# Keys by token made by VectorE block transposes and transfers in a linear-attention kernel with two feed-forward stages

### What does this kernel compute?

```python
# attention: B, H, S, D = 4, 8, 768, 48
f = 1.0 / (1.0 + np.exp(-f_logit))
for t in range(S):
    state = f[:, :, t, :, None] * state + np.einsum('bhd,bhe->bhde', k[:, :, t], v[:, :, t])
    y[:, :, t] = np.einsum('bhd,bhde->bhe', q[:, :, t], state)
# x: the heads side by side, [4, 768, 384]
h = x.transpose(0, 2, 1) @ U @ V                    # low rank (32) mix over the sequence
u = x + h.transpose(0, 2, 1)
x = u + np.maximum(u @ w_ch1, 0.0) @ w_ch2          # 384 -> 1536 -> 384
h = np.maximum(x @ w_in, 0.0)                       # 384 -> 1024
gate = 1.0 / (1.0 + np.exp(-conv3(h)))              # three taps along the sequence
out = h * gate @ w_out                              # 1024 -> 384
```

### What was edited?

For the near duos, T no longer runs on TensorE and ScalarE. VectorE transposes the keys in blocks of 32 by 32 (reading every fourth element) into near_p, and four transfers on SyncE's queue put the blocks where U reads them, in pieces of 128 bytes (64 bytes where a head's 48 features end). So that blocks of 32 partitions are whole, rows 112 to 127 of the key and query buffers are filled once, and the close-score products run over 128 rows. U stands one slot later behind T (two slots in the first feed-forward stage), Y with it; in the third duo of a batch both keep their slots. The close sums (near_sums to near_parts) go by four transfers for a duo, not sixteen. GpSimd's first gating of the keys waits for the product of queries and keys and for the gates, not for the gated queries.

```diff
@@ -86,9 +86,9 @@
 
 
 
-STEP_AT = {EVEN: -1, 0: 0, 1: 1, 2: 3, 3: 4, 4: 5, 5: 6, T: 7, U: 8, Y: 10}
-LATER = {(0, 0): {st: 1 for st in STEPS}, (0, 1): {st: 1 for st in STEPS}, (0, 2): {EVEN: 1, 0: 1, 1: 1, Y: -1},
-         (1, 2): {Y: -1}, (2, 2): {Y: -1}}
+STEP_AT = {EVEN: -1, 0: 0, 1: 1, 2: 3, 3: 4, 4: 5, 5: 6, T: 7, U: 9, Y: 11}
+LATER = {(0, 0): {st: 1 for st in STEPS}, (0, 1): {st: 1 for st in STEPS}, (0, 2): {EVEN: 1, 0: 1, 1: 1, U: -1, Y: -2},
+         (1, 2): {U: -1, Y: -2}, (2, 2): {U: -1, Y: -2}}
 
 
 def schedule():
...
@@ -207,7 +207,7 @@
 GATED_AT = numbered(lambda t: t[0] == "att" and t[2] < LEVELS and t[2] != 0 and not (t[1] < EARLY_K and t[2] == EVEN))
 PAIRED_AT = numbered(lambda t: t[0] == "att" and t[2] in (EVEN, 1))
 MERGED_AT = numbered(lambda t: t[0] == "att" and 2 <= t[2] < LEVELS)
-T_AT = numbered(lambda t: t[0] == "att" and t[2] == T)
+T_AT = numbered(lambda t: t[0] == "att" and t[2] == T and t[1] < DUOS)
 U_AT = numbered(lambda t: t[0] == "att" and t[2] == U)
 Y_AT = numbered(lambda t: t[0] == "att" and t[2] == Y)
 
...
@@ -465,6 +465,7 @@
         gates_begun, selves_begun, k_begun = sem("gates_begun"), sem("selves_begun"), sem("k_begun")
         merged_ready = sem("merged_ready")
         turned, k_end_ready = sem("turned"), sem("k_end_ready")
+        k_padded, k_turned_ready, k_end_moved = sem("k_padded"), sem("k_turned_ready"), sem("k_end_moved")
         update_done, decay_done, state_ready = sem("update_done"), sem("decay_done"), sem("state_ready")
         carried, y_done = sem("carried"), sem("y_done")
         x_copied, x_copied_last = sem("x_copied"), sem("x_copied_last")
...
@@ -496,11 +497,15 @@
 
         def near_moves(n):
 
-            return 16 * 4 * NEAR * near_duos(n)
+            return 16 * 4 * near_duos(n)
 
         def fours(ap):
 
             return ap.rearrange("p (n four) -> p four n", four=4)
+
+        def k_end_moves(n):
+
+            return 16 * 4 * (n - DUOS + 1)
 
         def self_products(n):
 
...
@@ -569,6 +574,14 @@
                     sp.wait_ge(cleared_k, 2 * n + 2)
                 else:
                     sp.wait_ge(update_done, updates(set_before(n)))
+                if n == DUOS:
+                    sp.dma_start(k_t[0][PR:P, :].rearrange("d (u t) -> d u t", u=2),
+                                 kT[0, 0:2, 0, 0:P - PR].rearrange("u d t -> d u t")).then_inc(k_padded, 16)
+                    sp.wait_ge(near_cleared, 1)
+                    sp.wait_ge(y_done, outputs(0))
+                    for buffer in (q_t[0], q_t[DUOS]):
+                        for g in range(GROUPS):
+                            sp.dma_start(buffer[PR:P, P * g:P * (g + 1)], near_sums[PR:P].rearrange("p c g -> p (c g)")).then_inc(k_padded, 16)
                 b, j = n // DUOS, n % DUOS
                 for par in range(1 if n < DUOS else 2):
                     sp.dma_start(k_t[set_of(n)][C * par:C * par + D, :].rearrange("d (u t) -> d u t", u=2),
...
@@ -607,11 +620,20 @@
                 sp.wait_ge(near_summed, near_step(n, NEAR_STEPS - 1))
                 if n > DUOS:
                     sp.wait_ge(near_added, near_duos(n - 1))
-                for i in range(NEAR):
-                    for part in range(4):
-                        sp.dma_start(near_parts[i::NEAR, part, :, :].rearrange("p j g -> p (j g)"),
-                                     near_sums[C // 2 * part:C // 2 * (part + 1), NEAR * i:NEAR * (i + 1), :].rearrange(
-                                         "p j g -> p (j g)")).then_inc(near_moved, 16)
+                for part in range(4):
+                    sp.dma_start(near_parts[:, part, :, :].rearrange("p j g -> p (j g)"),
+                                 near_sums[C // 2 * part:C // 2 * (part + 1), :, :].rearrange(
+                                     "p c g -> p (c g)")).then_inc(near_moved, 16)
+
+            def move_k_end(n):
+
+                sp.wait_ge(k_turned_ready, n - DUOS + 1)
+                for part in range(4):
+                    width = C // 2 if part % 2 == 0 else D - C // 2
+                    sp.dma_start(
+                        k_end_of(n).rearrange("p (g par d) -> p g par d", par=2, d=D)[:, :, part // 2, C // 2 * (part % 2):C // 2 * (part % 2) + width],
+                        near_p[C // 2 * part:C // 2 * (part + 1), :].rearrange(
+                            "p (x d) -> p x d", d=C // 2)[:, :, 0:width]).then_inc(k_end_moved, 16)
 
             def piece(i):
                 name, t, c, w = PIECES[i]
...
@@ -676,6 +698,8 @@
                         load_q(DUOS)
                 elif kind == "att" and task[1] >= DUOS:
                     n, st = task[1] + 1, task[2]
+                    if st == T:
+                        move_k_end(task[1])
                     if st == 2:
                         move_near(task[1])
                     if n == DUOS + 1 and st == 0:
...
@@ -760,6 +784,8 @@
                                                moving, start=True, stop=True, skip_group_check=True)
                     mm.then_inc(level_done, 1)
                 elif st == T:
+                    if n >= DUOS:
+                        return
                     if n == 0:
                         pe.wait_ge(padded, 5)
                     pe.wait_ge(k_ready, gated(n, LEVELS - 1))
...
@@ -771,7 +797,11 @@
                                            skip_group_check=True)
                     mm.then_inc(turned, 1)
                 elif st == U:
-                    pe.wait_ge(k_end_ready, turns(n))
+                    if n < DUOS:
+                        pe.wait_ge(k_end_ready, turns(n))
+                    else:
+                        pe.wait_ge(k_end_moved, k_end_moves(n))
+                        pe.wait_ge(last_taken, 2 * last_levels(n))
                     pe.wait_ge(loaded_v[i], 16 * set_use(n))
                     for u in range(2):
                         for r in range(PAIRS):
...
@@ -1317,10 +1349,12 @@
                     dve.wait_ge(loaded_q[q_of(n)], 32 * q_use(n))
                     dve.wait_ge(loaded_k[i], 32 * set_use(n))
                     if n == DUOS:
-                        dve.wait_ge(near_cleared, 2)
+                        dve.wait_ge(near_cleared, 1)
+                        dve.wait_ge(k_padded, 16 * 17)
                     else:
-                        dve.wait_ge(near_summed, near_step(n - 1, NEAR_STEPS - 1))
-                    nc.vector.tensor_tensor(near_p[0:PR, :].rearrange("p (four n) -> p four n", four=4), fours(q), fours(k),
+                        dve.wait_ge(k_end_moved, k_end_moves(n - 1))
+                    nc.vector.tensor_tensor(near_p[:].rearrange("p (four n) -> p four n", four=4),
+                                            fours(q_t[q_of(n)][:]), fours(k_t[i][:]),
                                             ALU.mult).then_inc(selves_ready, 1)
                     dve.wait_ge(gates_ready, n + 1)
                     dve.wait_ge(selves_ready, selves(n))
...
@@ -1414,6 +1448,16 @@
                         pairs = products(gates[i], blocks[i], st).rearrange("p (n two) -> p n two", two=2)
                         nc.vector.tensor_tensor(products(gates[i], blocks[i], st + 1), pairs[:, :, 0], pairs[:, :, 1],
                                                 ALU.mult).then_inc(merged_ready, 1)
+                elif st == T and n >= DUOS:
+                    if n == DUOS:
+                        dve.wait_ge(k_padded, 16 * 17)
+                    else:
+                        dve.wait_ge(k_end_moved, k_end_moves(n - 1))
+                    dve.wait_ge(level_done, levels(n, LEVELS - 1))
+                    dve.wait_ge(k_ready, gated(n, LEVELS - 1))
+                    dve.wait_ge(near_summed, near_step(n, NEAR_STEPS - 1))
+                    nc.vector.transpose(near_p[:].rearrange("p (q g i) -> p q g i", q=4, i=C // 2),
+                                        k_t[i][:].rearrange("p (g i q) -> p q g i", q=4, i=C // 2)).then_inc(k_turned_ready, 1)
                 elif st == T and n == DUOS - 1:
                     dve.wait_ge(vstack_hi, 1)
                     lo = slice(RANK, 2 * RANK)
...
@@ -1554,10 +1598,8 @@
                     pool.wait_ge(state_ready, states(n, chunks(n) - 1))
                 if (n, st) == (DUOS - 1, T):
                     pool.wait_ge(k_ready, gated(n, LEVELS - 1))
-                    nc.gpsimd.memset(near_p[96:P, :], 0.0).then_inc(near_cleared, 1)
+                    nc.gpsimd.memset(near_sums[:], 0.0).then_inc(near_cleared, 1)
                     pool.wait_ge(near_cleared, 1)
-                    nc.gpsimd.memset(near_sums[:], 0.0).then_inc(near_cleared, 1)
-                    pool.wait_ge(near_cleared, 2)
                 if near(n) and st == 0:
                     make_near(n, 0)
                 if st == 0 or st >= LEVELS:
...
@@ -1569,7 +1611,8 @@
                     pool.wait_ge(gates_ready, n + 1)
                 elif st == 0:
 
-                    pool.wait_ge(q_ready, scaled(n, EVEN))
```

(12 more changed lines are left out.)

### What does the profiler show before the change?

How to read it: one execution, slowest core, us unless ns; L and a number is a source line. 1 busy time by engine, 2 the same in 40 slices (tenths; PEclk the granted TensorE clock), 3 DMA queues, 4 the chain that set the end, 5 groups by cost and what they waited for, 6 DMA issues and landing times.

```text
span 701.8 us, 20327 instructions
## 1 busy us (share of the span) xinstructions
PE 661.1 (94%) x8860; PEld 626.9 (89%) x8860; DVE 433.7 (62%) x720; ACT 285.0 (41%) x580; POOL 323.1 (46%) x262
## 2 busy tenths in 40 slices
PE   3898988789999999999999999999999999999998
PEld 2786887779899899989989899989989999999997
DVE  6987675577587865556577866556487551221654
ACT  2145614323267542212267642213267641121764
POOL 6573955674673364272663455263563220030432
PEclk9999998989999999999999999999999999999999
DMA  8431624412201220210200210211000100000010
GB/s 191 115 93 40 159 62 143 117 39 69 70 6 35 69 60 4 69 28 25 68 7 35 70 58 6 69 26 25 25 6 1 36 34 1 1 1 1 0 35 35
DMA packets 29897, 33.94 MB, mean 48 GB/s; under 512 B 10768, under 2 KB 22800, under 8 KB 29808
## 3 DMA queue, kind: packets, MB, share of 16 engines
q1 hardware_dynamic: 28592, 30.67, 16.5%
q10 hardware_dynamic: 1216, 1.97, 1.1%
HBM read 27.31 MB, written 4.72 MB: 46 GB/s over the span
## 4 chain that ended last, share of the span: by engine, by line
PE 73%; POOL 11%; DVE 9%; issue 4%; DMA 1%; ACT 1%; SPq 0%; POOLq 0%; DVEq 0%; ACTq 0%
PE acc L910 6%; PE hb L891 5%; PE hb L892 5%; PE hb L893 5%; PE acc L950 5%; PE acc L911 5%; PE acc L915 5%; PE att L759 5%; PE acc L958 5%; PE acc L951 5%; POOL near_p L1602 4%; PE hb L930 4%; PE hb L932 4%; PE hb L931 4%; POOL k_t L1585 2%
## 5 line engine op out<-in xcount | busy, mean ns | idle before, releaser
L1103 ACT ACTIVATE r_hi<-hb 128x386 fp32r<-128x386 f32 (+1 forms) x96 | 47.2, 492 | 224.1 <-PE hb L893 224.0
L1481 DVE SCALAR_TENSOR_TENSOR r_lo<-hb,r_hi 128x386 fp32r<-128x386 f32 (+1 forms) x96 | 53.0, 552 | 130.0 <-ACT r_hi L1103 129.9
L1639 POOL TENSOR_TENSOR r_lo<-conv,r_hi 128x384 fp32r<-128x384 f32 x64 | 65.2, 1018 | 130.9 <-ACT r_hi L1118 130.9
L910 PE MATMUL acc<-r_hi,w_ch_hi 128*128 128x386 f32 (+1 forms) x288 | 103.1, 358 | 6.9 <-DVE x L1489 6.9
L1585 POOL TENSOR_TENSOR k_t<-k_t,blocks 112x512 f32<-112x512 f32 x60 | 82.5, 1377 | 56.0 <-PE att L759 46.7
L1506 DVE SCALAR_TENSOR_TENSOR conv<-hb,convw,conv 128x384 f32<-128x384 f32 x128 | 78.9, 616 | 32.8 <-ACT conv L1135 30.0
L911 PE MATMUL acc<-r_hi,w_ch_lo 128*128 128x386 f32 (+1 forms) x288 | 98.4, 342 | 0.0
L891 PE MATMUL hb<-u_hi,w_ch_hi 128*128 128x386 f32 (+1 forms) x288 | 98.2, 341 | 0.0
L892 PE MATMUL hb<-u_hi,w_ch_lo 128*128 128x386 f32 (+1 forms) x288 | 97.6, 339 | 0.0
L893 PE MATMUL hb<-u_lo,w_ch_hi 128*128 128x386 f32 (+1 forms) x288 | 97.1, 337 | 0.0
L950 PE MATMUL acc<-w_out_hi,r_hi 128*128 128x384 f32 x191 | 66.9, 350 | 0.9 <-DVE ostage L1489 0.9
(11 more groups left out here) (185 smaller groups left out, 1378.1 us busy)
## 6 DMA issues: line engine op xcount, KB each, us to landing
v_p<-in_vn_dram SPq DMA_DIRECT2D x12, 384.0 KB, 3.7
out_dram<-ostage SPq DMA_DIRECT2D x23, 192.0 KB, 2.0
gates<-in_fT_dram SPq DMA_DIRECT2D x20, 192.0 KB, 3.5
q_t<-in_qT_dram SPq DMA_DIRECT2D x20, 192.0 KB, 3.6
k_t<-in_kT_dram SPq DMA_DIRECT2D x20, 192.0 KB, 3.4
ostage<-in_w_ch_dram SPq DMA_DIRECT2D x14, 192.0 KB, 3.3
near_parts<-near_sums SPq DMA_DIRECT2D x144, 4.0 KB, 1.7
conv<-in_w_ch_dram SPq DMA_DIRECT2D x10, 192.0 KB, 2.7
```

The lines of the kernel that those rows point to most:

```text
L910: pe.matmul(o, wh[:, j, ws], r_hi[:, s, 0:width], start=(j == 0), stop=False)
```

### How fast was the old version?

| | before |
|---|---|
| time, median of 3 runs | 704.08 us (703.86 to 706.73) |
| the profiled execution: its time, its span | 703.58 us, 701.8 us |
| TensorE (PE) busy | 661.1 us, 94% |
| VectorE (DVE) busy | 433.7 us, 62% |
| ScalarE (ACT) busy | 285.0 us, 41% |
| GpSimd (POOL) busy | 323.1 us, 46% |
| chain that ended last | PE 73%, POOL 11%, DVE 9%, issue 4%, DMA 1%, ACT 1% |
| stretch 410 to 560 us | PE busy 147.93 of 150 us, DVE 94.59, ACT 58.83, POOL 71.66 |
| T on TensorE, all twelve duos | 96 transposing matmuls |
| T on ScalarE | 12 copies of 128x768, 0.8 us each |

### What was predicted before the run?

TensorE was taken to bound the kernel where the change acts: 24 us lost waiting for key transfers and 7 us gained from removed transposes gave 704 + 17 = 721 us, between 697 and 744; slower had chance 0.69.

### Faster or slower?

The kernel now needs 11.4% more time.

The kernel after takes 784.57 us (median of 4 runs, 783.54 to 785.49), the kernel before 703.97 us in the same comparison (703.25 to 706.73). The ratio is 1.1136, 95% interval 1.1103 to 1.117: 80.6 us slower.

What follows compares the result with a forecast made beforehand.

Steps and rivals of the forecast that it cites:

- The chain from transpose to landing: Before the state update: transpose 1.24 us, four transfers landing 5.8 us later, 2.4 us available, so TensorE waits some 3.4 us.
- the mean of 2.7 us: TensorE's wait before the state update, averaged over nine pairs, lowered from 3.4 us for overlapping small waits: 24 us lost.
- TensorE is late by as much: The later state update also loads the next keys later, but TensorE's equal lateness offsets this; no cost was added.
- They only relieve an idle queue: Four close-sum transfers instead of sixteen merely relieve an idle queue; no gain was counted.
- The 7 us off TensorE: Eight transposing matmuls removed from TensorE in each of nine pairs, about 0.79 us each time: 7 us gained.

Runs made afterwards that it cites:

- the kernel with two queues: Kernel after with padding by two early transfers, transpose at the end of level 5, key transfers halved between SyncE's and ScalarE's queues: 723.44 us, ratio 1.0258.

### Why was the prediction wrong?

The direction was right and the size was not: 17 us slower was forecast, with at most 744 us, and it was 80.6 us slower, 784.6 us. The main cause of the outcome was named: TensorE stands before the state update for keys that come by transfer, 46.6 us in nine updates, one for each changed duo (a duo is 256 tokens, three to a batch). With the four key transfers of each duo left out the kernel takes 723.3 us, so they account for 61.3 of the 80.6 us. With the same transfers started one step earlier it takes 728.8 us, so what costs is when they start. All else is smaller. What each step made of it:

- **The chain from transpose to landing.** The forecast had four transfers land 5.8 us after the transpose, by a row of a load in small pieces; in the duo comparable with it they took 5.9 us. The transpose itself was put at 1.24 us, like a transposing reduction of the same size, and takes 2.0 us. So the sum gave 3.4 us of waiting, and that duo shows 4.2.
- **The step that failed: the mean of 2.7 us.** One duo in one place had given 3.4 us; I lowered it for all nine because other waits might overlap, and no row showed that. The nine waits average 5.2 us (46.6 / 9): 4.1 to 5.1 us in the first two duos of a batch and 6.4 to 6.6 us in the third. The third was overlooked: it keeps its slots, so TensorE reaches the update 0.3 us after the transpose ends (437.0 and 436.7 us), where the sum had 2.4 us of work in between for every duo, and its transfers take 6.7 to 6.9 us instead of 5.8. 46.6 us stand where 24 were put.
- **The clock was left out.** After each of the nine waits TensorE runs at half its clock (a granted clock of 0.50, 1.2 GHz of 2.4) for 3.4 to 6.2 us. Keeping it busy with spare matmuls during six of the waits made the kernel 8.9 us faster, 1.5 us for each on average. Nine such waits would make 13 us, an estimate and rather too low, since one of the six still ended at half clock; with it the transfers' account is nearly closed: 46.6 + 13 = 60 of 61.3.
- **The padding was left out.** The diff fills 16 rows of two query buffers by sixteen transfers on the queue that then loads the first changed duo; they hold it for 11.3 us, and TensorE stands 10.8 us in the first batch. Filled by two transfers that may start earlier, 12.8 us come back.
- **The later places were put at nothing.** "TensorE is late by as much" was the argument that the later state update costs nothing by itself; it spoke of the loads of the next keys. The later places alone (update and output one slot later, in the kernel before) cost 11.3 us: the state updates then stand on VectorE right ahead of the next duo's first product, TensorE stands 2.4 instead of 1.0 us three times, and each time its clock falls to half behind it.
- **"They only relieve an idle queue"** was said of the four close-sum transfers. Alone they make the kernel 6.2 us faster (ratio 0.9921, 0.9896 to 0.9946): in the first batch that queue brings weights; before, ScalarE waits 8.0 us for them, GpSimd 7.1 us for ScalarE, and TensorE 3.2 us for GpSimd.
- **The 7 us off TensorE** were right as a size where nothing else waits (the long part of a batch, with two duos, shrank by 2.1 us), but in the part where VectorE is busy with the convolution its 2.0 us transpose loses 2.0 us again. With no key transfers, early padding, the old places and an early transpose the kernel takes 697.1 us (0.9899 of before, 0.9877 to 0.9922), with four close-sum transfers alone 698.3 us: 1 to 2 us apart, inside the noise, and not 7.

The account: 61.3 for the key transfers, 12.8 for the padding, 11.3 for the later places, 6.2 gained by fewer close-sum transfers, and 1.5 gained by the transposes (0.9899 for 0.9921) give 77.7 of 80.6 us. The parts were measured one at a time in different surroundings, two in the kernel before and two in the kernel after, so the sum is a check and not a proof; the other 2.9 us were not pursued. The products over 128 rows and GpSimd's other wait, both in the diff, were never tried alone.

Could the change be mended? Starting the transpose one step earlier, right behind the last gating of the keys, and nothing else, brings 728.8 us from 784.6. No version with the transfers had a median under 723 us: longer pieces shorten the transfers but make the update's weight loads strided, 2.15 for 0.94 us; with a second issuing engine each transfer took longer; shifting the middle duo of two batches one slot later added waits (734.6 us for 723.4). What beats both kernels is the old one with the close sums by four transfers, 698.3 us.

### What carries over to other kernels?

Taking 0.8 us off the engine that bounds the kernel, here TensorE, is worth nothing if its replacement is a chain that ends after TensorE gets there: add up the chain from the last thing it must wait for, at every place in the schedule and not at one, and use the sum as it comes out. Add to each wait of four microseconds and more on TensorE the slow stretch behind it (all nine had one here, and so had some of 2.0 to 2.5 us). And read the diff for what it adds to a queue once, at the start: sixteen small transfers in front of a load cost more here (12.8 us) than all the transposes that the change removed (7 us).

### What did the hardware show that I had not expected?

- With the later places alone, a wait of 2.4 us on TensorE was followed by a granted clock of 0.61 (from 312 to 316 us); in the kernel after one of 4.16 us was followed by 0.54 and 0.60. In the kernel before the first of these waits is 1.0 us long, and 1.00 follows it. The length of the wait does not decide alone. In the kernel with two queues the clock stayed at 1.00 behind a wait of 2.58 us (at 338.9 us) and fell to 0.50 behind one of 2.52 us (at 507.1 us); with spare matmuls it fell behind a wait of 1.99 us and not behind one of 1.82 us.
- 27 spare matmuls in each of six waits gained 8.9 us for the whole kernel, though the transfers that were waited for landed no earlier after their issue.
- A weight load of 64 columns read with a stride of 32 bytes took 214 ns, one of 48 columns without a stride 122 ns (medians); the update of 64 matmuls took 2.15 for 0.94 us. Width and stride were changed together, so their shares are open.
- 4,096 pieces of 64 and 128 bytes between partitions landed in 5.9 us with the transfer engines up to 0.87 busy; the same keys in 512 pieces of 1,024 bytes took about 4.6 us from the first issue (495.62 us) to the update's start (500.18 us). The Trainium skill, "DMA: Bandwidth & Descriptors", section "Why small descriptors are slow (HBM only)", says that transfers from SBUF to SBUF, as these are, do not suffer from small pieces; here one with 1,024 pieces of 128 bytes landed in 3.7 us and one with 128 pieces of 1,024 bytes, the same amount, in 2.7 us (medians), so the measurement decides against it.
